# The engine that issues the key and value loads of the later attention units: SyncE in place of ScalarE

### What is the reference?

```python
# q, k, v: (4, 8, 576, 64); pool = 8
k_p = k.reshape(B, H, Sp, pool, D).mean(axis=3)
v_p = v.reshape(B, H, Sp, pool, D).mean(axis=3)
scores = scale * np.matmul(q, k_p.transpose(0, 1, 3, 2))
attn = softmax(scores)
x = np.matmul(attn, v_p)            # then (B*S, H*D) = (2304, 512)
# layer 1: w_in (512, 2048), w_out (2048, 512)
h = x @ w_in
g = np.where(h >= 1, h, np.where(h <= -1, 0.0, (h + 1) ** 2 / 4))
x = g @ w_out
# layer 2: the same shapes
h = x @ w2_in
g = np.maximum(h, 0.0) + np.log1p(np.exp(-np.abs(h)))
out = g @ w2_out
```

### What does the change do?

The keys of units 9 to 15 and the values of units 9 to 15 were loaded by DMAs that ScalarE issued inside `shared_turn`, behind its copy of the transposed keys or its store of the attention result. They are issued by SyncE, in its loop over the quads: keys at k = 0, 1, 3, 4, 6, 7, 9, ahead of the query squares of the same unit, and values at k = 2, 4, 5, 7, 8, 10, 11, behind the squares (if there are any at that k) and ahead of the store of quad k. The waits and the semaphores that the loads raise are the same. The loads of unit 8 stay as they were.

```diff
+KEYS_AT = {3 * a // 2: FIRST + a + 1 for a in range(REST - 1)}
+VALUES_AT = {(3 * a + 2) // 2: FIRST + a for a in range(1, REST)}
 SQUARES_AT = {max(0, (3 * a - 1 + 1) // 2): FIRST + a + 1 for a in range(REST - 1)}
...
+            def load_one_k(u):
+
+                sp.wait_ge(qk_transposed, u)
+                sp.dma_start(k_in(u), k_src[u]).then_inc(k_one_loaded, 16)
+
+            def load_one_v(u):
+
+                sp.wait_ge(attended, u)
+                sp.dma_start(v_in(u), v_src[u]).then_inc(v_one_loaded, 16)
+
...
                 if k == QUADS - 2:
                     load_ops(0, NT)
+                if k in KEYS_AT:
+                    load_one_k(KEYS_AT[k])
                 if k in SQUARES_AT:
                     load_squares(SQUARES_AT[k])
+                if k in VALUES_AT:
+                    load_one_v(VALUES_AT[k])
                 store_ops(0, k)
...
-            def load_shared_k(u):
-
-                act.wait_ge(qk_transposed, u)
-                act.dma_start(k_in(u), k_src[u]).then_inc(k_one_loaded, 16)
-
-            def load_shared_v(u):
-
-                act.wait_ge(attended, u)
-                act.dma_start(v_in(u), v_src[u]).then_inc(v_one_loaded, 16)
-
...
                     if new:
                         copy_qk(u)
-                        if FIRST < u < UNITS - 1:
-                            load_shared_k(u + 1)
                 elif r == 1:
                     if old:
                         copy_p(u - 1, 1)
                     if new:
-                        if u == FIRST:
-                            load_shared_k(u + 1)
                         for h in range(2):
                             exp_scores(u, h)
                 elif old:
                     store_x(u - 1)
-                    if new and u > FIRST:
-                        load_shared_v(u)
```

### What does the profiler show before the change?

How to read it: one execution, slowest core, us unless ns; L and a number is a source line. 1 busy time by engine, 2 the same in 40 slices (tenths; PEclk the granted TensorE clock), 3 DMA queues, 4 the chain that set the end, 5 groups by cost and what they waited for, 6 DMA issues and landing times.

```text
span 810.3 us, 12744 instructions
## 1 busy us (share of the span) xinstructions
PE 802.3 (99%) x4942; PEld 779.8 (96%) x4942; DVE 506.4 (62%) x593; ACT 409.5 (51%) x671; POOL 326.6 (40%) x318
## 2 busy tenths in 40 slices
PE   9999999999999999999999999999999999999998
PEld 8679999899999999999999999999999999999998
DVE  4967675652233497768798883333333889778763
ACT  5876555555345444435364665444445643544432
POOL 6877786765546430000010277677765500000000
PEclk9999999999999999999999999999999999999999
DMA  8937776774554797465560036656658998845854
GB/s 192 210 105 216 222 235 184 211 237 156 174 206 156 265 389 281 158 244 196 181 232 3 0 137 231 217 202 206 231 206 294 379 408 254 255 164 201 230 127 79
DMA packets 137276, 167.62 MB, mean 207 GB/s; under 512 B 66048, under 2 KB 125824, under 8 KB 132608
## 3 DMA queue, kind: packets, MB, share of 16 engines
q1 hardware_dynamic: 99400, 157.95, 57.7%
q10 hardware_dynamic: 37816, 8.85, 5.2%
HBM read 96.01 MB, written 70.78 MB: 206 GB/s over the span
## 4 chain that ended last, share of the span: by engine, by line
PE 92%; POOL 2%; ACT 1%; SPq 1%; DMA 1%; DVE 1%; issue 0%; DVEq 0%; POOLq 0%
PE ps L1806 42%; PE ps L1730 24%; PE ps L1746 22%; PE ps L1677 1%; PE ps L1633 1%; PE ps L1830 1%; SPq L558 1%; PE ps L1657 1%; DMA v_raw<-in_v_dram 1%; POOL v_raw L726 1%; SPq L553 0%; DVE xs L1332 0%; ACT qT L870 0%; POOL v_raw L729 0%; POOL ops L796 0%
## 5 line engine op out<-in xcount | busy, mean ns | idle before, releaser
L1806 PE MATMUL ps<-xs,Tm 128*128 128x384 f32 x1968 | 341.9, 334 | 0.1
L1806 PEld LDWEIGHTS ps<-xs,Tm 128*128 128x128 f32 x1968 | 341.1, 188 | 0.4 <-issue 0.4
L1730 PE MATMUL ps<-xs,W 128*128 128x384 f32 x1152 | 208.2, 337 | 0.7 <-DVE xs L1332 0.4
L1730 PEld LDWEIGHTS ps<-xs,W 128*128 128x128 f32 x1152 | 198.8, 188 | 6.3 <-issue 5.1
L985 ACT ACTIVATE xs<-ops 128x768 fp32r<-128x768 f32 (+1 forms) x149 | 112.5, 825 | 155.5 <-PE ps L1806 146.8
L1332 DVE TENSOR_TENSOR xs<-ops,xs 128x768 fp32r<-128x768 f32 (+1 forms) x149 | 131.8, 946 | 1.4 <-ACT xs L985 1.4
L794 POOL TENSOR_TENSOR ops<-ops 128x384 f32<-128x384 f32 x48 | 62.0, 1293 | 133.5 <-DVE ops L1376 78.3
L1746 PE MATMUL ps<-Xo_t,Wo 128*128 128x384 f32 x576 | 108.4, 335 | 0.8 <-DVE u L1397 0.7
L1376 DVE SCALAR_TENSOR_TENSOR ops<-ps,t_a 128x768 f32<-128x768 f32 x48 | 45.9, 957 | 92.7 <-ACT t_a L1003 91.9
L1746 PEld LDWEIGHTS ps<-Xo_t,Wo 128*128 128x128 f32 x576 | 100.4, 188 | 1.7 <-DVE u L1397 1.0
L1001 ACT ACTIVATE t_a<-ps 128x768 f32<-128x768 f32 x48 | 39.0, 813 | 100.1 <-PE ps L1730 100.1
(11 more groups left out here) (106 smaller groups left out, 730.6 us busy)
## 6 DMA issues: line engine op xcount, KB each, us to landing
gops<-ops SPq DMA_DIRECT2D x48, 1344.0 KB, 5.8
ops<-gops SPq DMA_DIRECT2D x36, 1536.0 KB, 6.6
w_raw<-in_moe_w_in_dram SPq DMA_DIRECT2D x16, 512.0 KB, 7.1
t_raw<-in_moe_w_out_dram SPq DMA_DIRECT2D x6, 1024.0 KB, 10.9
X<-gops SPq DMA_DIRECT2D x11, 384.0 KB, 6.6
out_dram<-y_out ACTq DMA_DIRECT2D x88, 48.0 KB, 2.5
k_raw<-in_k_dram SPq DMA_DIRECT2D x8, 288.0 KB
q_raw<-in_q_dram SPq DMA_DIRECT2D x16, 144.0 KB, 6.3
```

Of the source, the lines that this page charges most:

```text
L1730: last = mm(banks[:, tb, :], W[:, slot, part, c, f * P:(f + 1) * P], x[:, x_part, at:at + TB], start=c == 0 and s == 0, stop=c == KC - 1 a ...
L1806: last = mm(banks[:, d, :], t[:, part, j, d * P:(d + 1) * P], g[:, g_part, at * TB:(at + 1) * TB], start=at == 0 and s == 0, stop=at == JJ ...
```

### How fast was the old version?

| | |
|---|---|
| time before, median of 3 (lowest to highest) | 812.37 us (811.83 to 827.18) |
| time of the profiled execution | 812.15 us |
| its span in the profile | 810.3 us |
| TensorE (matmul) busy | 802.3 us, 99% |
| VectorE busy | 506.4 us, 62% |
| ScalarE busy | 409.5 us, 51% |
| GpSimd busy | 326.6 us, 40% |
| share of the chain that ended last, TensorE | 92% |
| granted TensorE clock | 1.00 |
| ScalarE's issues of later keys, 7 of them | 58.95 to 150.86 us, 0.31 us each at the median |
| ScalarE's issues of later values, 7 of them | 79.50 to 178.24 us, 0.31 us each at the median |

### Faster or slower?

New time over old: 1.034, so slower.

The changed kernel takes 839.7 us (839.49 to 856.05, 4 runs) and the kernel before 812.4: the ratio is 1.034, with a 95% interval of 1.0325 to 1.0353. That is 27.3 us or 3.4% more. The forecast was 825.4 us, with a range of 816 to 832.

The account below looks back on a forecast made before the run. TensorE, busy for 802.3 of 810.3 us, was taken to bound the kernel. Stalls of 3.5 + 3 + 4 + 3 + 2 = 15.5 us, less 2.5, gave 812.4 + 13 = 825.4 us, with a range of 816 to 832.

Parts of the forecast that it names:

- Direction and main mechanism: SyncE's in-order queue brings some keys and values after TensorE wants them: 13 us slower; slower by over 2% had chance 0.23.
- The five places: TensorE stalls for keys of units 9 and 11 (3.5, 3 us) and values of 10, 12, 14 (4, 3, 2 us).
- the keys of unit 9: Behind the weight load issued at 62.69 us, they land at about 68; TensorE's transpose comes at about 71: 3.5 us stall.
- The sum of the waits: Five TensorE stalls for late keys and values add up to 15.5 us, before 2.5 us is taken off.
- the values of unit 10: Issued at 109.6 us, 3 to land, 2.9 to sum; TensorE goes on at 115.5 against 111.51: 4 us.
- My reason for the place: Values of units 10 and 12 come behind query loads that wait for a score: 4 and 3 us.
- The 2.5 us that I took off: Taken off the 15.5 us of stalls because a stall lets the queues catch up.

Follow-up runs that it names:

- the first profiled execution: The changed kernel with no further edit, profiled with the granted clock already low (0.57 from 20 to 60 us) well ahead of the change: 856.05 us.

### Why was the prediction wrong: right about the late loads, short by their size and by the clock?

**Direction and main mechanism were right.** I had said that TensorE bounds the kernel, that ScalarE's issues are worth nothing to it, and that SyncE's program in order would bring keys and values after TensorE wants them. That is the main cause: with the loads put at other places of SyncE's program (keys ahead of the weight load, and the values of units 10, 12 and 14 one quad earlier, ahead of a store) the kernel takes 812.67 us against 812.04 before, while the change as made takes 839.7. SyncE issues all of the loads there too, so the relief of ScalarE is worth nothing, as forecast.

**The five places were the right ones.** The keys of units 9 and 11 and the values of 10, 12 and 14 are the only ones that TensorE came to wait for. For the keys of unit 9 I had put the landing at about 68 us, behind a weight load issued at 62.69 that lands in 7.1 at the median; the two add up to 69.8, so 68 was not worked out from them. GpSimd's first sum came at 68.89 and TensorE's product at 71.63, where I had said about 71.

**The sum of the waits was too small.** Forecast 3.5 + 3 + 4 + 3 + 2 = 15.5 us, measured in this order 3.7 + 1.9 + 7.5 + 4.35 + 3.1 = 20.6 us. The term that was most off is the values of unit 10, 4 us against 7.5. I had given them 3 us to land, and they needed 6.7 from the start of the issue to GpSimd's first sum: a store of 1344 KB, 288 KB of keys and four query loads stood ahead of them in SyncE's queue, and the issue itself took 3.20 us. In another run of the change, with products put into TensorE's waits, the same load in the same order needed 5.1 us, so the order alone doesn't fix the 6.7. Issued only 1.0 us behind the store it took longer: 9.2 us with the values ahead of the query loads, and 8.7 with keys and values at the head of SyncE's turn. The Trainium skill, "DMA: Bandwidth & Descriptors", section "Queues, rings and completion order", says that the loads of an issuing engine are taken from its rings in order, and that the DMA engines go round between the rings of SyncE and of ScalarE. The traces agree with the order within SyncE's queue. Whether ScalarE's queue gets a load past SyncE's transfers they don't show: from there the late values of units 10, 12 and 14 were first summed 3.8, 4.4 and 7.7 us after their issue, against 6.7, 3.9 and 9.8 from SyncE, but with other transfers ahead of them.

**My reason for the place was partly wrong.** I had blamed the query loads, which wait for scores, for the late values of units 10 and 12. With the values put ahead of those query loads the kernel still took 837.8 us and TensorE still waited 5.7 and 3.3 us. What counts is the store that SyncE issues before it comes to that quad at all: with keys and values at the head of the turn the waits for units 10 and 12 were still 2.8 and 3.2 us, and only ahead of that store they were gone.

**The 2.5 us that I took off were wrong.** I took them off because a stall would let the queues catch up. TensorE has 99% of the span in the kernel before; the five waits are 20.6 us, of which 0.5 were there before, and its idle time from 60 to 230 us grew by 20.0, so each wait is added whole.

**The step that failed is one that the sum didn't have: TensorE's clock behind a wait.** I had counted each wait for its length. Behind four of the five, all over 3 us, the granted clock was at 0.50 for some microseconds, and the same products took up to twice as long: a group of eight took 2.19 us in place of 1.19. Between 60 and 230 us the mean clock was 0.94. That took 8.6 us from the work, and with 20.0 us of idle time it explains 28.4 us, by which the time from SyncE's fifth weight load, just ahead of the first moved load, to the end had grown. The 8.6 us divide into 1.7, 2.2, 3.0 and 1.7 behind waits of 3.71, 7.47, 4.35 and 3.10 us. With products put into the waits, the clock was at 1.00 from 60 to 230 us and the same stretch grew by 33.7 us for 33.8 us of such products, so by nothing beyond. The Trainium skill, "TensorE: Matmul & The Clock Gate", section "HAM oscillation — how this bites in real kernels", says that this happens: a wait for a DMA between two bursts of products can drop the array to half its clock, and the next burst starts slowly. The trace agrees for four of the five. The 1.93 us wait for the keys of unit 11 left the clock at 1.00, but in the first profiled execution the same wait, of 1.86 us, was followed by 0.50.

**The sum as it should have been:** 20 of idle time and 8.5 of clock on top of 812 are 840.5 us; measured are 839.7 and, in the traced run, 840.6. Forecast were 13 in all. Of the 15.5 us between, 7 are waits that were too small or taken off, and 8.5 the clock.

**What stays open.** The clock's cost behind a wait was 1.7 to 3.6 us in these traces, and what decides between less and more was not tested. The run with products in the waits shows that with the same late loads and no idle time the clock isn't low; a run whose products only just fit the waits, which would show the gain as time, was not made. Why the clock can be low already in the attention phase, ahead of the change (0.57 from 20 to 60 us in two traces), was not looked into; it explains none of the difference above, which stands between runs without it.

### What carries over to other kernels?

When a load moves from one engine's program to another's, compare the time of its new issue with the time its first reader wants it, and count what stands ahead in the new queue; a fixed place in a loop of stores is early or late by a whole turn. Here three loads of values one turn earlier, ahead of a store, and the keys ahead of a weight load gave back the entire 3.4%. In a kernel whose TensorE is never idle, price a wait of some microseconds at its length and 1.7 to 3.6 us on top for the low clock behind it. That is an estimate from the waits in these traces, where 20.0 us of idle time cost 28.4 us and 17.2 us cost 26.5. Where a load has a buffer that is free early, give it the earliest turn at which its wait is already fulfilled, ahead of the store of that turn.

### What did the runs show of the hardware?

- The issue of a load of values on SyncE took 0.31 to 3.20 us for the same 288 KB, the longest behind four query loads, a load of keys and a store (1.49 us in the same order in the run with products in TensorE's waits); ScalarE's issues of the same loads took 0.31.
- Waits of TensorE of 2.83 us and more were followed by a granted clock of 0.50, in the changed kernel's trace and in those of the three variants with late loads and no products put into the waits. Of the shorter ones, those of 1.93 and 2.44 us were not, and one of 1.86 us was.
- The low clock took 1.7 to 3.6 us from the work behind one such wait, and the amount didn't follow the wait's length: 2.2 us behind 7.47 us, 3.0 behind 4.35, 3.1 behind 3.36, 1.7 behind 3.71.
- 288 KB of values, issued at most 2.2 us behind a store of 1344 KB, were first summed 7.0 to 9.8 us after the issue.
- A product of the 128x128 identity with itself in fp32 shows as two records of 0.275 us in the trace but costs 0.23 us in a row of many (12.67 us for 56).
